# Gate, value and second-layer input products as seven block products over pairs of tiles, with the split weight sums streamed from DRAM

## The chip, the cores and the metric

The kernel runs on one core of a Trainium2 chip. The metric is device time in microseconds (us), the median of three runs: 1217.6 us for the kernel before (1216.77 to 1218.74).

## What is computed

```python
# x: (2, 3008, 256), filt: (1505, 256)
Y = np.fft.rfft(x, axis=1) * (filt_r + 1j * filt_i)[None]
y = np.fft.irfft(Y, n=3008, axis=1).reshape(6016, 256)
# first layer, d_ff = 1536
y = (1 / (1 + np.exp(-(y @ w_gate))) * (y @ w_val)) @ w_out
# second layer, d_ff = 2048
h = y @ w_in
out = (h * (1 / (1 + np.exp(-1.702 * h)))) @ w2_out
```

6016 tokens of 256 numbers go through a Fourier filter along the tokens of each of the two batches and then through two gated layers. All is float32.

## The kernel before

**Front.** The Fourier filter of length 3008 = 64 x 47 is done as matrix products with small cosine and sine matrices: stage A over the input, a transposition through DRAM (`a_scratch`), stage B, a product with the filter (VectorE, ScalarE and GpSimd), stage C, again through DRAM (`c_scratch`), stage D. For batch 0 stages A, B and C stand ahead of everything else; for batch 1 stage A too, and B and C are mixed into later phases (`b_place`, `c_place`). Stage D makes the tokens of one tile, 256 features (two halves k of 128 rows) by up to 512 tokens, from up to seven rows of `d_in`; tile 0 ahead of the layers, the others inside them (`d_place`).

**Layers.** There are 12 tiles, six for each batch: five of 512 tokens and one of 448. A phase is (layer, tile), and `PHASES` sets the order (1,0), (1,1), (2,0), (1,2), (2,1) and so on. The hidden features go in chunks of 128, 12 in layer 1 and 16 in layer 2. Every float32 operand is kept as a high and a low part (type fp32r), and `products` makes a product from three matmuls: high x high, high x low, low x high. TensorE runs for each chunk

- `up1`: gate and value, each over k = 0, 1, so 4 products or 12 matmuls into two of the four banks `pre`; or `up2`: 2 products, 6 matmuls, into one bank
- `down` of the chunk two or three before (`LAG1`, `LAG2`): 2 output halves, 6 matmuls, added up in the banks `acc` over the whole phase

ScalarE takes the sigmoid of a bank (`gate`, line 620), VectorE multiplies it with the value or with itself (line 769), copies the high part into a ring `gh` (line 774) and subtracts for the low part `gl` (line 776). At the second chunk of a phase ScalarE empties `acc` of the phase before (line 636). The result of layer 1 is split into `yh`, `yl`; the result of layer 2 goes to DRAM from GpSimd's queue.

**Weights.** Both layers' weights lie in SBUF for the whole run as high and low parts, `w1h`, `w1l`, `w2h`, `w2l`; they are loaded raw, once, and split by ScalarE (`high_of_w1`, `high_of_w2`) and VectorE (`low_of_w1`, `low_of_w2`) in phases (1,0) and (1,1).

**What sets the order.** The order on each engine is written out by hand; each engine is served in order, and semaphores join them. A wait holds up all that stands behind it on its engine.

## Time and profile before

| | |
|---|---|
| median of three runs | 1217.6 us |
| the profiled execution, own time | 1218.65 us |
| its span (first to last instruction) | 1216.9 us |
| PE (matmuls) busy | 1200.6 us, 99% |
| DVE (VectorE) busy | 706.7 us, 58% |
| ACT (ScalarE) busy | 331.0 us, 27% |
| POOL (GpSimd) busy | 23.5 us, 2% |
| granted TensorE clock, mean | 0.999 of full speed |
| DMA | 63.35 MB, mean 52 GB/s |

The busy times of matmuls are a union over overlapping records: a record of a 512-column matmul lasts about 0.39 us while the next one starts 0.23 us later. What a matmul costs is therefore read from the distance of two starts. The profiled execution's own time is 1.75 us longer than its span and 1.05 us above the median.

### The profile page before, as it was taken

The page shows a single profiled execution, that of the slowest core. Times are in us where ns is not written, and L with a number is a line of the kernel's source. Part 1 is how long each engine was busy: PE and PEld are TensorE (multiplying, and loading weights), DVE is VectorE, ACT ScalarE, POOL GpSimd, SP SyncE. Part 2 cuts the span into 40 slices and gives each one's busy share as a digit, 9 for nine tenths or more (in the row PEclk, how much of TensorE's full clock was granted, in tenths as well). Part 3 has the DMA queues.
Part 4 walks back from the last instruction along what each step waited for, and adds up shares of the span by engine and source line. Part 5 has one row for each costly group of instructions (what it writes and reads, how often), then busy time and mean ns, then how long its engine had stood idle before and what let it go on. Part 6 is the DMA issues. An engine that isn't in the chain of part 4 may idle for free.

```text
span 1216.9 us, 13811 instructions
## 1 busy us (share of the span) xinstructions
PE 1200.6 (99%) x5386; PEld 986.6 (81%) x5386; DVE 706.7 (58%) x1181; ACT 331.0 (27%) x545; POOL 23.5 (2%) x27
## 2 busy tenths in 40 slices
PE   8899999999999999999999999999999999999999
PEld 2368888888888888898888988888888888889888
DVE  0566666546676666667644644654654654664665
ACT  4632332212242243233221221221221221221222
POOL 0400000000000000000000000000000000000000
PEclk9999999999999999999999999999999999999999
DMA  9979002001030032012000100000100000000000
GB/s 374 365 205 309 10 1 72 18 1 23 27 104 27 17 96 61 1 61 63 21 18 1 23 16 1 20 18 1 24 18 1 14 20 1 1 5 13 1 18 16
DMA packets 34064, 63.35 MB, mean 52 GB/s; under 512 B 2736, under 2 KB 22400, under 8 KB 32368
## 3 DMA queue, kind: packets, MB, share of 16 engines
q1 hardware_dynamic: 31824, 56.17, 14.4%
q0 software_dynamic: 1552, 5.70, 1.1%
q8 instruction: 42, 0.69, 0.2%
q10 hardware_dynamic: 624, 0.60, 0.2%
q14 instruction: 22, 0.18, 0.1%
HBM read 43.72 MB, written 18.74 MB: 51 GB/s over the span
## 4 chain that ended last, share of the span: by engine, by line
PE 94%; DMA 4%; ACT 1%; SPq 1%; DVE 0%; issue 0%; POOL 0%; DVEq 0%; ACTq 0%; POOLq 0%
PE pre L902 18%; PE pre L904 18%; PE pre L903 18%; PE acc L902 12%; PE acc L903 12%; PE acc L904 12%; PE fft L875 3%; DMA x_fg<-x_dram 2%; DMA b_main<-a_scratch 1%; ACT pre L552 0%; PE fft L902 0%; PE fft L904 0%; PE fft L903 0%; DMA d_in<-c_scratch 0%; DMA a_scratch<-a_fg 0%; PE pre L830 0%
## 5 line engine op out<-in xcount | busy, mean ns | idle before, releaser
L769 DVE TENSOR_TENSOR sig<-sig,pre 128x512 f32<-128x512 f32 (+1 forms) x336 | 227.1, 676 | 393.2 <-PE pre L904 237.0
L620 ACT ACTIVATE sig<-pre 128x512 f32<-128x512 f32 (+1 forms) x336 | 197.7, 588 | 772.0 <-PE pre L904 728.5
L776 DVE TENSOR_TENSOR gl<-sig,gh 128x512 fp32r<-128x512 f32 (+1 forms) x336 | 228.9, 681 | 11.6
L902 PE MATMUL pre<-xh,w1h 128*128 128x512 f32 (+1 forms) x528 | 203.2, 385 | 0.2 <-DVE xl L749 0.2
L904 PE MATMUL pre<-xh,w1l 128*128 128x512 f32 (+1 forms) x528 | 203.2, 385 | 0.0
L903 PE MATMUL pre<-xl,w1h 128*128 128x512 f32 (+1 forms) x528 | 203.1, 385 | 0.0
L774 DVE CAST gh<-sig 128x512 fp32r<-128x512 f32 (+1 forms) x336 | 141.7, 422 | 35.1 <-DVE sig L769 0.9
L902 PE MATMUL acc<-gh,w2h 128*128 128x512 f32 (+1 forms) x384 | 149.8, 390 | 0.1
L902 PE MATMUL pre<-yh,w2h 128*128 128x512 f32 (+1 forms) x384 | 148.0, 385 | 0.0
L904 PE MATMUL acc<-gh,w2l 128*128 128x512 f32 (+1 forms) x384 | 148.0, 385 | 0.0
L903 PE MATMUL acc<-gl,w2h 128*128 128x512 f32 (+1 forms) x384 | 147.9, 385 | 0.0
L904 PE MATMUL pre<-yh,w2l 128*128 128x512 f32 (+1 forms) x384 | 147.9, 385 | 0.0
L903 PE MATMUL pre<-yl,w2h 128*128 128x512 f32 (+1 forms) x384 | 147.9, 385 | 0.0
L902 PEld LDWEIGHTS pre<-xh,w1h 128*128 128x128 f32 x528 | 99.1, 188 | 18.6 <-issue 0.2
L904 PEld LDWEIGHTS pre<-xh,w1l 128*128 128x128 f32 x528 | 99.1, 188 | 18.3
L903 PEld LDWEIGHTS pre<-xl,w1h 128*128 128x128 f32 x528 | 99.1, 188 | 18.3
L902 PE MATMUL acc<-gh,w1h 128*128 128x512 f32 (+1 forms) x288 | 111.1, 386 | 0.0
L903 PE MATMUL acc<-gl,w1h 128*128 128x512 f32 (+1 forms) x288 | 110.9, 385 | 0.0
L904 PE MATMUL acc<-gh,w1l 128*128 128x512 f32 (+1 forms) x288 | 110.9, 385 | 0.0
L904 PEld LDWEIGHTS acc<-gh,w2l 128*128 128x128 f32 x384 | 72.1, 188 | 13.6
L904 PEld LDWEIGHTS pre<-yh,w2l 128*128 128x128 f32 x384 | 72.1, 188 | 13.6
L902 PEld LDWEIGHTS pre<-yh,w2h 128*128 128x128 f32 x384 | 72.1, 188 | 13.4
(95 smaller groups left out, 942.3 us busy)
## 6 DMA issues: line engine op xcount, KB each, us to landing
x_fg<-x_dram SPq DMA_DIRECT2D x8, 1024.0 KB, 12.5
filt_bg<-filt_dram SPq DMA_DIRECT2D x12, 512.0 KB, 3.8
out_dram<-y_sb POOLq DMA_DIRECT2D x10, 512.0 KB, 3.1
w_raw<-w_dram SPq DMA_DIRECT2D x4, 1024.0 KB, 9.2
d_in<-c_scratch SPq DMA_DIRECT2D x11, 288.0 KB, 4.0
a_scratch<-a_fg SPq DMA_DIRECT2D x16, 192.0 KB, 10.5
filt_fg<-filt_dram SPq DMA_DIRECT2D x3, 1024.0 KB, 12.6
w_raw<-w_dram SPq DMA_DIRECT2D x6, 512.0 KB, 6.4
```

The source lines that it names most:

```text
L620: nc.scalar.activation(sig[:, n % 2, 0:w], pre[:, bank, 0:w], ACT.Sigmoid, scale=scale).then_inc(sig_ready, 1)
L769: nc.vector.tensor_tensor(gated[:, n % 2, 0:w], sig[:, n % 2, 0:w], pre[:, other, 0:w], ALU.mult).then_inc(gated_ready, 1)
L774: nc.vector.tensor_copy(gh[:, n % RING, 0:w], gated[:, n % 2, 0:w]).then_inc(gh_ready, 1)
L776: nc.vector.tensor_tensor(gl[:, n % RING, 0:w], gated[:, n % 2, 0:w], gh[:, n % RING, 0:w].bitcast(F32), ALU.subtract).then_inc(split_read ...
L875: mm = nc.tensor.matmul(fft[:, k, dst:dst + hi - lo], d_in[0:2 * SLOTS, i - i0, k * P:(k + 1) * P], mat_d[:, lo:hi], start=True, stop=True)
L902: nc.tensor.matmul(dst, wh, h, start=start, stop=False)
L903: nc.tensor.matmul(dst, wh, l, start=False, stop=False)
L904: return nc.tensor.matmul(dst, wl, h, start=False, stop=stop)
```

## The change

**Pairs.** Work now goes over six pairs of tiles, (layer, pair). In a batch the pairs are 512 + 512, 512 + 512 and 480 + 480 tokens. A step is one pair with two chunks of hidden features. In layer 1 a pair has 12 steps, in turn gate (kind G) and value (V); in layer 2 eight (U). `STEPS` lists them, 120 in all.

**Seven products.** In a step a 2 x 2 block matrix of weights (feature chunk by k) meets a 2 x 2 block matrix of tokens (k by tile). The eight block products are replaced by seven products of sums of blocks (`PRODUCTS`: weight block, token block, bank), each from three matmuls. Sums of weights are made by GpSimd (`sums_of_w`), sums of tokens by GpSimd (`sums_of_blocks`) or, for the first pair, by VectorE (`sum_of_first`). The four result blocks A, B, C, D come about in three banks of `pre`: product 1 lies in bank 0, ScalarE copies it to bank 1 (`fork`), product 6 is added there; product 5 lies in bank 3, is copied to SBUF (`keep_p5`), and VectorE adds it twice: bank 1 + product 5 into bank 2 (`merge_c`), and later bank 1 + product 5 into `h_d` (`merge_d`). Product 2 is added onto bank 0 (block A), 7 onto bank 1, 3 onto bank 2 (block C), 4 onto bank 1 (block B).

**Down products** are as many as before, 24 matmuls for two chunks and two tiles. They stand between the products of the step after (`down`, `down_item`). `acc` now takes four banks, and `empty_acc` copies two banks at a time.

**High parts** of the gated values are now made by ScalarE (`high_of_gated`) in place of VectorE.

**Weights.** Built once (phases (1,0), (1,1), (2,0)) as seven blocks, high and low, stored to DRAM (`store_up`, `store_down`), and in all later steps loaded again, 0.92 MB for each step and 0.52 MB for each two chunks of down weights, into rings of four places (`load_up`, `load_down`).

**Front.** `EARLY` goes from 16 to 22; `load_d(0)` loads the 11 rows of `d_in` that tiles 0 and 1 need; stage D of both runs ahead of the first step.

The core of the diff:

```diff
-EARLY = 16
+EARLY = 22
...
+UP_RING, DOWN_RING = 4, 4
+PHASES = [(1, 0)] + [ph for p in range(1, PAIRS) for ph in ((1, p), (2, p - 1))] + [(2, PAIRS - 1)]
+SETS = {1: F1C, 2: F2C // 2}
+STEPS = [(ph, g) for ph in PHASES for g in range(SETS[ph[0]])]
...
+PRODUCTS = {1: (0, 0, 0), 5: (4, 2, 3), 6: (5, 5, 1), 2: (2, 1, 0), 7: (1, 4, 1), 3: (6, 3, 2), 4: (3, 6, 1)}
...
+            def sums_of_blocks(s, w, base, done):
+                nc.gpsimd.tensor_tensor(s[:, 4, 0:w], s[:, 3, 0:w], s[:, 2, 0:w], ALU.subtract).then_inc(done, 1)
...
+            def empty_acc(phase, t):
+                act.wait_ge(consumed[(BLOCK_B, BLOCK_C)[t]], fed(last_step(phase) + 1))
...
+                nc.scalar.copy(kept[:, 2 * t:2 * t + 2, 0:w], acc[:, 2 * t:2 * t + 2, 0:w]).then_inc(acc_copied[t], 1)
...
+            def fork(n):
...
+                act.wait_ge(p1_done, n + 1)
+                nc.scalar.copy(pre[:, 1, 0:w], pre[:, 0, 0:w]).then_inc(forked, 1)
+            def keep_p5(n):
...
+                act.wait_ge(p5_done, n + 1)
+                nc.scalar.copy(p5_sb[:, 0:w], pre[:, 3, 0:w]).then_inc(p5_kept, 1)
...
+                fork(n)
+                keep_p5(n)
...
+                if n and kind(n - 1) != "G":
+                    high_of_gated(n - 1, BLOCK_B)
+                if before and g == 3 - layer:
+                    empty_acc(before, 0)
...
+            def merge_c(n):
...
+                dve.wait_ge(p5_kept, n + 1)
+                dve.wait_ge(u1_done, n + 1)
+                nc.vector.tensor_tensor(pre[:, 2, 0:w], pre[:, 1, 0:w], p5_sb[:, 0:w], ALU.add).then_inc(merged_c, 1)
+            def merge_d(n):
...
+                dve.wait_ge(u2_done, n + 1)
+                nc.vector.tensor_tensor(h_d[:, n % 2, 0:w], pre[:, 1, 0:w], p5_sb[:, 0:w], ALU.add).then_inc(merged_d, 1)
...
+                merge_c(n)
...
+                if kind(n) == "G":
+                    merge_d(n)
+                else:
+                    gated(n, BLOCK_A)
+                    merge_d(n)
+                    low_of_gated(n, BLOCK_A)
+                    gated(n, BLOCK_D)
+                    gated(n, BLOCK_C)
+                    gated(n, BLOCK_B)
+                    low_of_gated(n, BLOCK_D)
+                    low_of_gated(n, BLOCK_C)
+                    low_of_gated(n, BLOCK_B)
...
+            stage_d(1, 0)
+            stage_d(0, 0)
+            stage_d(1, 1)
+            stage_d(0, 1)
...
+                if i == 6:
+                    pe.wait_ge(forked, n + 1)
+                if i == 7:
+                    pe.wait_ge(merged_c, n + 1)
+                if i == 4:
+                    pe.wait_ge(merged_d, n + 1)
...
+                else:
+                    product(n, 1)
+                    product(n, 5)
+                    down(n, 0)
+                    product(n, 6)
+                    product(n, 2)
+                    down(n, 1)
+                    product(n, 7)
+                    product(n, 3)
+                    down(n, 2)
+                    job(n)
+                    product(n, 4)
+                    down(n, 3)
```

TensorE before, one chunk of layer 2: three rows (lines 902 to 904) are one product, `yh`, `yl` the tokens, `w2h`, `w2l` the weights, `gh`, `gl` the gated values; in brackets what the first matmul of a product waits for:

```order
L902 MATMUL pre<-yh_62,w2h_55 128x512 [waits gated_ready]
L903 MATMUL pre<-yl_63,w2h_55 128x512
L904 MATMUL pre<-yh_62,w2l_56 128x512
...
L902 MATMUL acc<-gh_60,w2h_55 128x512 [waits split_ready]
L903 MATMUL acc<-gl_61,w2h_55 128x512
L904 MATMUL acc<-gh_60,w2l_56 128x512
...
L902 MATMUL pre<-yh_62,w2h_55 128x512 [waits gated_ready]
```

TensorE now, from the second step of phase (2,0): products 5, 6, 2 and 7 (`area0`, `ups`) and between them down products (`ring0`, `downs`); lines 1332 to 1334 are one product, of which mostly the first is shown:

```order
L1332 MATMUL pre<-area0_57,ups_53 128x512 [waits p5_kept]
...
L1332 MATMUL acc<-ring0_67,downs_54 128x512 [waits split_ready,acc_copied1]
...
L1332 MATMUL pre<-area0_57,ups_53 128x512 [waits forked]
L1333 MATMUL pre<-area0_57,ups_53 128x512
L1334 MATMUL pre<-area0_57,ups_53 128x512
L1332 MATMUL acc<-ring0_67,downs_54 128x512 [waits split_ready,acc_copied0]
...
L1332 MATMUL pre<-area0_57,ups_53 128x512
...
L1332 MATMUL pre<-area0_57,ups_53 128x512 [waits merged_c]
```

The down products have moved in between the products of the step. Product 6 waits for `fork`, product 7 for `merge_c`, and the third down product of this step for `acc_copied0`, ScalarE's copy of the second pair of `acc` banks.

ScalarE before, at the same place of the program (phase (2,0), around its second chunk); line 636 is the copy that empties `acc`, 620 the sigmoid, 591 and 643 high parts of tokens, 556 of a matrix of stage B:

```order
L636 COPY y_sb_64<-acc 128x1024 [waits y_ready,consumed]
L620 ACTIVATE sig_59<-pre 128x512 [waits pre_ready,split_ready] x8
L591 CAST xh_57<-fft 128x512 [waits d_done,val_ready]
...
L643 CAST yh_62<-y_sb_64 128x1024 [waits y_copied,pre_ready]
...
L556 CAST mat_bh_73<-mats_52 128x128
```

ScalarE now, the start of the second step of (2,0); 949 is `fork`, 957 `keep_p5`, 982 the high part of a gated block, 920 `empty_acc`, 860 and 865 high parts of weights, 972 a sigmoid:

```order
L949 COPY pre<-pre 128x512 [waits p1_done,gated_ready]
L957 COPY p5_sb_56<-pre 128x512 [waits p5_done,merged_d]
L982 CAST ring0_67<-sig_58 128x512 [waits consumed3,gated_ready]
L920 COPY ys_69<-acc 128x1024 [waits y_ready,consumed3]
L860 CAST ups_53<-ups_raw_80 128x896 [waits w_sums]
L865 CAST downs_54<-downs_raw_81 128x512 [waits draw_loaded1]
L972 ACTIVATE sig_58<-pre 128x512 [waits out_a,split_ready]
```

The copy that `acc_copied0` counts stands behind `keep_p5` and behind a high part, and each of those behind what it waits for.

VectorE before, one chunk of layer 1 in a phase with batch 1's stages (lines 698, 706, 717, 722 are theirs); lines 769, 774 and 776 stand in this order for every chunk:

```order
L698 SCALAR_TENSOR_TENSOR swap_bg_67<-swap_bg_67,swap_sign_50,filt_bg_65 128x256 x2
L706 TENSOR_TENSOR prod_bg_68<-prod_bg_68,swap_bg_67 128x512 [waits cross_ready,direct_ready]
L769 TENSOR_TENSOR sig_59<-sig_59,pre 128x512 [waits sig_ready,val_ready]
L774 CAST gh_60<-sig_59 128x512 [waits gated_ready,consumed]
L776 TENSOR_TENSOR gl_61<-sig_59,gh_60 128x512 [waits gh_ready]
L717 TENSOR_TENSOR bl_bg_76<-b_bg_66,bh_bg_70 128x512 [waits bh_ready]
L722 TENSOR_TENSOR prodl_bg_78<-prod_bg_68,prodh_bg_77 128x512 [waits prodh_ready]
```

VectorE now, from a step V of a 480-token pair into the step G behind it; 1169 is `merge_c`, 1179 `merge_d`, 1193 a gated block, 1199 its low part, 1147 a low part of layer 2's tokens, 1098 and 1093 of batch 1's stages:

```order
L1169 TENSOR_TENSOR pre<-pre,p5_sb_56 128x480 [waits u1_done,p5_kept,sig_ready]
L1147 TENSOR_TENSOR area0_57<-ys_69,area0_57 128x512 [waits y_high]
L1098 TENSOR_TENSOR prodl_bg_76<-prod_bg_62,prodh_bg_75 128x512 [waits prodh_ready]
L1193 TENSOR_TENSOR sig_58<-sig_58,pre 128x480 [waits out_a,sig_ready]
L1179 TENSOR_TENSOR h_d_55<-pre,p5_sb_56 128x480 [waits u2_done,gated_ready]
L1199 TENSOR_TENSOR ring0_67<-sig_58,ring0_67 128x480 [waits gh_ready]
L1193 TENSOR_TENSOR sig_58<-sig_58,h_d_55 128x480 [waits merged_d,sig_ready]
L1193 TENSOR_TENSOR sig_58<-sig_58,pre 128x480 [waits out_c,sig_ready]
L1193 TENSOR_TENSOR sig_58<-sig_58,pre 128x480 [waits out_b,sig_ready]
L1199 TENSOR_TENSOR ring0_67<-sig_58,ring0_67 128x480 [waits gh_ready] x3
L1169 TENSOR_TENSOR pre<-pre,p5_sb_56 128x480 [waits u1_done,p5_kept,gated_ready]
```

The copies to high parts (line 774) are gone. `merge_c` of the step G stands behind the last low part of the step V, which waits for ScalarE's high part (`gh_ready`), and that one stands behind ScalarE's `keep_p5` of the step G.

## Rows read from the trace of the kernel before

**Rows 1.** Windows: length, busy us (count) by engine, clock, DMA share, GB/s
```profile
80.00:100.00 20.00, 20.00 (x96) 16.77 (x95) 15.27 (x23) 7.32 (x11) 0.00 (x0) 1.00 0.87 255
900.00:1000.00 100.00, 100.00 (x457) 83.34 (x456) 54.34 (x90) 22.19 (x35) 1.37 (x2) 1.00 0.04 11
```

**Rows 2.** What PE waited for: us in total, times, longest
```profile
PE acc L838 <- DMA b_main<-a_scratch: 4.7, 3, 3.1
...
PE pre L902 <- DVE xl L749: 0.2, 1, 0.2
```

**Rows 3.** Timeline of PE: start, duration, instruction, idle before and releaser
```profile
37.71 2.40 PE L838 MATMUL acc<-b_main,mats 128*128 128x512 f32 x4 [3.08 <-DMA b_main<-a_scratch]
...
70.07 1.88 PE L896 MATMUL acc<-mats 128*128 128x512 f32 x4
72.56 2.87 PE L875 MATMUL fft<-mats,d_in 96*128 96x94 f32 x24 [0.61 <-DMA d_in<-c_scratch]
75.58 0.47 PE L902 MATMUL pre<-xh,w1h 128*128 128x512 f32 x1 [0.15 <-DVE xl L749]
...
83.84 0.39 PE L902 MATMUL acc<-gh,w1h 128*128 128x512 f32 x1
...
87.92 0.39 PE L902 MATMUL acc<-gh,w1h 128*128 128x512 f32 x1
...
97.34 0.47 PE L902 MATMUL acc<-gh,w1h 128*128 128x512 f32 x1
```

**Rows 4.** Timeline near the end, 448-column matmuls, PE and ACT
```profile
1189.10 0.36 PE L902 MATMUL acc<-gh,w2h 128*128 128x448 f32 x1
...
1191.53 0.36 PE L902 MATMUL acc<-gh,w2h 128*128 128x448 f32 x1
...
1213.56 0.37 PE L904 MATMUL acc<-gh,w2l 128*128 128x448 f32 x1
...
1213.96 0.53 ACT L677 COPY y_sb<-acc 128x448 f32<-128x448 f32 x1 [1.24 <-PE acc L904]
```

**Rows 5.** VectorE by line and form: count, busy us, mean ns, idle before
```profile
L776 DVE TENSOR_TENSOR gl<-sig,gh 128x512 fp32r<-128x512 f32 x280 | 193.9, 692 | 9.7
L769 DVE TENSOR_TENSOR sig<-sig,pre 128x512 f32<-128x512 f32 x280 | 192.3, 687 | 338.9 <-PE pre L904 204.8 <-ACT sig L620 134.2
...
L737 DVE TENSOR_TENSOR w1l<-w_raw,w1h 128x1024 fp32r<-128x1024 f32 x6 | 7.3, 1222 | 3.9 <-ACT w1h L577 2.5 <-POOL fft_work L519 1.4
```

**Rows 6.** ScalarE by line
```profile
L620 ACT ACTIVATE sig<-pre 128x512 f32<-128x512 f32 (+1 forms) x336 | 197.7, 588 | 772.0 <-PE pre L904 728.5 <-DVE gl L776 43.5
L636 ACT COPY y_sb<-acc 128x1024 f32<-128x1024 f32 (+1 forms) x23 | 23.0, 1001 | 43.4 <-PE acc L904 43.4
...
L562 ACT CAST bh_bg<-b_bg 128x512 fp32r<-128x512 f32 x12 | 7.3, 610 | 0.0
...
L552 ACT COPY pre<-acc 64x512 f32<-64x512 f32 x16 | 8.9, 558 | 6.9 <-PE acc L838 5.7 <-DVE fft_work L698 0.7
```

**Rows 7.** GpSimd by line
```profile
L519 POOL TENSOR_TENSOR fft_work<-fft_work 128x512 f32<-128x512 f32 x12 | 15.2, 1268 | 48.2 <-DVE fft_work L698 48.1
```

**Rows 8.** Chain that ended last: start us, us, engine, what
```profile
67.50 5.02 DMA d_in<-c_scratch
72.56 1.55 PE fft L875 x12
74.13 0.59 ACT xh L591
74.74 0.70 DVE xl L749
```

**Rows 9.** Windows in the front, columns as in Rows 1
```profile
54.00:56.00 2.00, 2.00 (x6) 0.76 (x4) 1.76 (x5) 1.91 (x4) 1.09 (x2) 1.00 1.08 419
38.00:40.00 2.00, 2.00 (x5) 0.77 (x5) 0.00 (x0) 1.04 (x2) 0.00 (x0) 0.79 0.94 289
40.00:42.00 2.00, 1.82 (x3) 0.24 (x1) 1.79 (x4) 1.33 (x4) 0.16 (x1) 0.50 1.02 354
```

**Rows 10.** Page, DMA issues: count, KB each, us to landing
```profile
x_fg<-x_dram SPq DMA_DIRECT2D x8, 1024.0 KB, 12.5
filt_bg<-filt_dram SPq DMA_DIRECT2D x12, 512.0 KB, 3.8
```

More of the change, by code:

```diff
@@ new lines, in last_step, with kind, scored, fed @@
+def last_step(phase):
+    return first_step(phase) + SETS[phase[0]] - 1
+def kind(n):
+    (layer, p), g = STEPS[n]
+    return "U" if layer == 2 else "GV"[g % 2]
+def scored(n):
+    return sum(kind(i) != "V" for i in range(n))
+def fed(n):
+    return sum(kind(i) != "G" for i in range(n))
+FED = [n for n in range(len(STEPS)) if kind(n) != "G"]
+def feed_phase(q):
+    return STEPS[FED[q]][0]
+def first_feed(q):
+    return q == 0 or feed_phase(q - 1) != feed_phase(q)
+def last_feed(q):
+    return q == len(FED) - 1 or feed_phase(q + 1) != feed_phase(q)
@@ new lines, in feed_pair, with feed_order, down_item, streamed @@
+def feed_pair(q):
+    return q - fed(first_step(feed_phase(q)))
+def feed_order(q):
+    return (BLOCK_D, BLOCK_A, BLOCK_C, BLOCK_B) if first_feed(q) else (BLOCK_A, BLOCK_D, BLOCK_C, BLOCK_B)
+def down_item(n, i):
+    q = fed(n) - 1
+    if q < 0:
+        return None
+    if kind(n) == "V":
+        i += 4
+    return q, feed_order(q)[i // 2], i % 2
+def streamed(n):
+    return sum(i not in BUILT and i % UP_RING == n % UP_RING for i in range(n + 1))
+def built(n):
+    return BUILT.index(n)
@@ L446, in _ @@
                 load_filt(p)
-            load_w1(0)
+            for n in range(2):
+                load_up(n)
             for p in range(len(C_PIECES)):
```

1036 lines of the change are left out of this document (645 added, 391 removed).

## The prediction

> **What bounds the kernel now.** I read the busy times by window first, then TensorE's waits, its timeline, the rows of the helping engines, the chain of waits, and last the DMA rows.
>
> In the windows the reader is to see a full PE column (20.00 of 20 us, 100.00 of 100) at granted clock 1.00 [rows 1]. Busy is no proof that matmuls follow each other closely, so the waits come next: the longest are in the front, on transfers, and past the first matmul of the layers (0.2 us) none is listed [rows 2]. The timeline gives the price of a matmul. From 83.84 to 87.92 us lie 18 matmuls of 512 columns, 0.2267 us each; 0.2267 us held beside 255 GB/s of DMA [rows 1, 3]. Near the end 12 of 448 columns take 2.43 us, 0.2025 each [rows 4]. The layers start at 75.58 us and the last matmul starts at 1213.56 [rows 3, 4]. Before, a tile has 12 x 18 + 16 x 12 = 408 matmuls of layers; ten tiles at 512 and two at 448 give 4080 x 0.2267 + 816 x 0.2025 = 1090.2 us. The other 48 us are batch 1's stages B and C (72 matmuls, 16.3 us) and stage D of eleven tiles. So TensorE bounds the layers with nothing to spare, and a saved matmul is worth its spacing, until a wait appears.
>
> VectorE and ScalarE have room: 54.34 and 22.19 us of 100 [rows 1]. Only how fast they answer can matter.
>
> **The seven products.** A pair has 12 x 21 + 6 x 24 = 396 matmuls in layer 1 and 8 x 45 = 360 in layer 2, 756 where two tiles had 816; six pairs save 360. At 480 columns I take the middle of the two spacings, 0.2146 us. Then 3024 x 0.2267 + 1512 x 0.2146 = 1010.0 us: **-80.2 us**.
>
> The Trainium skill, "TensorE: Matmul & The Clock Gate", section "Back-to-back issue gap", gives columns / 2.4 + 2.5 ns, 215.8 ns at 512 columns. The trace has 226.7, so it does not agree; by the page's spacing the saving would be some 4 us less.
>
> **Stage D.** The new tile bounds cut it into 160 matmuls in place of 148. Tile 0's twelve take 2.87 us, 0.24 each [rows 3]: **+2.6** (1 to 2.9).
>
> **The first load of d_in.** It takes 5.02 us now, ahead of stage D [rows 8]. Each half grows from 6 to 11 rows, 288 to 528 KB, and the first step needs both tiles. In full proportion that is +4.2, for a fixed latency 0; I take **+2.5**.
>
> **Steps 0 and 1.** Let stage D start at 0. Its four units of 1.44 us end at 5.75 (tile 1's part is moved, not added). Then everything waits on a chain in which each link is a VectorE operation (0.69) or a ScalarE one (0.59), passed on within 0.02 to 0.15 us [rows 5, 6, 8]. VectorE: low part of block 0 until 4.35, sum 2 until 5.1; ScalarE's high part; VectorE's low part until 6.5; sum 5 until 7.2, high, low until 8.6. ScalarE serves in order: high 5 ends at 7.9, `fork` 8.55, `keep_p5` 9.2, high 1 at 9.8. VectorE waits for it (low 1 until 10.55), then `merge_c` 11.3, sum 4 and its parts 13.4, low 3 at 14.1, sum 6 at 14.8, `merge_d` 15.5, low 6 at 16.3. So the products start at 5.75, 6.6, 8.7, 10.65, 13.5, 14.2 and 16.4 and end at 17.05, where 21 matmuls need 4.8 from 5.75: **+6.5**. Step 1 has no down products either; `fork` stands behind ScalarE's high parts of weights and four sigmoids (19.4), `merge_d` behind a low part of 896 columns: **+2.3**. The wait of 0.15 us before 75.58 is all that this place cost before.
>
> **A usual step.** A product of three matmuls is 0.68 us (u) and is finished 0.17 us after the next one starts, as a record lasts 0.39. Between product 1 and 6 lie product 5 and a down product (2 u, in layer 2 3 u): `fork` needs 0.17 + 0.6 and fits. Between 6 and 7 lie as many, between 7 and 4 too: `merge_d` fits. VectorE has 12 operations for a G and a V (8.2 us of 15 at 0.69), ScalarE 12; a U has 10 and 10 in 10.2 us. With the low and high parts of tokens 12 of 10.2 us: 8.3. It fits. VectorE's copies to high parts go to ScalarE; that gains nothing, since TensorE waited for none of them [rows 2].
>
> *The handoff from V to G* is the tight one. Count from the end of product 4 of V. Product 5 of G is done at 3 u + 0.17 = 2.21; `keep_p5` ends at 2.82; the high part of block B (line 562's kind, 0.61) at 3.35; its low part at 4.08; `merge_c` at 4.7 (back to back operations overlap by 0.08); product 7 may start at 7 u = 4.76. With 0.05 to 0.14 for the handover [rows 6, 8] and 0.08 for a restarted first matmul (0.47 against 0.39, rows 3) I take 0.1 for each of 30 handoffs: **+3**. Product 7 and all TensorE work are queued behind it. The trace has no VectorE write to PSUM; nearest are 0.69 with a PSUM input and 1.22 at twice the size [rows 5], so 0 to 0.6 for each handoff, 0 to 18 us; I take the row of equal size.
>
> *Emptying acc in layer 2.* In the second step of each of the six phases (2, p), the third down product stands right behind product 6. It needs the second copy of `acc` (1.00 us, rows 6), and that stands on ScalarE behind `keep_p5` and a high part. From the end of product 5: 0.2 + 0.55 + 0.5 + 1.0 = 2.2 us, while TensorE arrives after 2 u = 1.36. With handover and restart 1.1 x 6 = **+6.5** (5 to 7). In layer 1 the same copy is needed four products after product 5's end and is in time. Before, `down` of a new phase came so late that no such wait is listed.
>
> *Phases that build weights.* Parts of 896 columns (about 1 us) stand between `merge_c` and `merge_d`. In (1,0) the steps V with parts of tokens are late by 0.6, those of G by 0.25, the one with two parts by 1.3: 3.5; (1,1) 0.5; (2,0) 1.5: **+5.5** (0 to 10).
>
> *Weights from DRAM.* G and V together need 2 x 0.92 + 0.52 MB in 15 us, 157 GB/s, U 1.44 MB in 10.2, 141 GB/s; the front moves 419 [rows 9]. A load is issued three steps ahead, 22 us; 512 KB land in 3.8 us alone and 1024 KB in 12.5 in a crowd [rows 10]. Hidden: 0 (either row).
>
> **Tail.** The last 24 down products wait about 1 us for the last low parts, where 0.4 us were lost. **+0.6**. Copy and store as before.
>
> **Sum.** -80.2 + 2.6 + 2.5 + 8.8 + 3 + 6.5 + 5.5 + 0.6 = -50.7 us. From the profiled execution's own 1218.65 that is 1168; its median lies 1.05 lower, so I predict 1167 us.
>
> **Rivals.**
>
> *A. The steps are clean.* All handoffs and weight parts fit; steps 0 and 1 and the acc copies hold. -80.2 + 2.6 + 1 + 8 + 5 gives 1154, without the acc waits 1149. For: 45 idle us in 100 on VectorE [rows 1]. Against: the acc wait follows from orders alone. Chance 0.15.
>
> *B. The handoffs are dearer.* VectorE's writes to PSUM take 1.2 us: 0.5 x 30 = +15. And the clock falls in steps 0 and 1, where TensorE works 40% of the time: after the gap of 3.08 us [rows 3] the clock was 0.79, then 0.50, i.e. 1.2 GHz [rows 9]; the 14 products of the two steps at twice 0.68 give up to +7. Together 1181 to 1190. Against: one gap here is 2 to 3 us, the waits of the front were of like size and most of it ran at 1.00. Chance 0.18. The Trainium skill, "TensorE: Matmul & The Clock Gate", section "What's actually happening", says that the slow clock is the default and activity releases it; rows 9 agree.
>
> *C. GpSimd holds up VectorE.* GpSimd now makes 44 sums of token blocks, 1.27 us each [rows 7], while VectorE reads two SBUF inputs for low parts. If each blocked VectorE for half its length, 44 x 0.63 = 28 us, of which U's slack of 0.7 us takes most: +5 to +25, so 1172 to 1192. No row shows GpSimd beside such an operation, so none decides it. Chance 0.05. The Trainium skill, "SBUF — State Buffer", section "Who interferes with whom", has this rule: a VectorE instruction with two SBUF inputs and a GpSimd one that reads SBUF exclude each other for a whole instruction.
>
> *D. Slower: the weight stream.* If SP's queue gave one load after another at the crowded 10 to 12 us, a step G or V of 7.5 us could not be fed. It decides where the rate falls short so far that a step takes 0.43 us more (51 us over 119 steps), near 149 GB/s in layer 1; at 12.5 us for each of 66 layer-1 steps it would be +330. For: stores and loads share one queue, and a store's landing gates a load. Against: 419 GB/s in the same rows. Price at 130 GB/s: 60 steps by 1.6 us, 1264. Chance 0.04.
>
> That the change doesn't do what it says is excluded by its order: 4536 matmuls of layers.
>
> **How the numbers follow.** The forecast as summed, 1156 to 1180, has 0.58; A 0.15, B 0.18, C 0.05, D 0.04. The range 1149 to 1190 leaves out D, the upper end of C and of a doubled B, and a little below A, together under 0.2. A measurement of this kernel tells 0.2% (2.4 us) from no change. Faster takes A, B, C and the forecast, less a margin of 0.02 for chains I have not followed: 0.94. Same 0.01, slower 0.05.
>
> **What would show it.** Spacing 0.227 us in a stretch without waits; the first product after stage D and a first step of 11 us; PE waits on ScalarE's copy of `acc`, six of about 1 us; many small waits on `merge_c` in steps G; waits on `merge_d` in (1,0); no waits on `ups` or `downs` loads; clock 1.00 past step 1. The prediction is wrong if a step of a late phase takes much more than 33 or 45 spacings, if a load of weights is waited for, or if VectorE's operations show gaps behind GpSimd's sums.

## The result, and the profile after

The changed kernel takes 1204.65 us (median of 4 runs, 1203.48 to 1205.72), the kernel before 1217.71 us beside it (1216.77 to 1218.74): ratio 0.9892, 95% interval 0.9875 to 0.9909. It is 13 us faster. 1167 was predicted and 1149 to 1190 allowed: the sign was right, the size and the range were wrong. Three quarters of the expected gain are missing, and the question of the experiments is where they are.

The page of the changed kernel, its share of busy times and its DMA issues (count, KB each, median us to landing):

```profile
PE 1147.7 (95%) x5026; PEld 914.7 (76%) x5026; DVE 735.2 (61%) x1151; ACT 681.9 (57%) x1205; POOL 132.5 (11%) x150
...
ups<-up_scratch SPq DMA_DIRECT2D x100, 896.0 KB, 4.7
downs<-down_scratch SPq DMA_DIRECT2D x70, 512.0 KB, 5.2
```

TensorE's union of records is 95% of a span of 1203.6 us. The 896 KB loads of seven-block weights land in 4.7 us, the 512 KB ones in 5.2. Neither name appears among TensorE's waits (us in total, times, longest), which answer to [rows 2]:

```profile
PE pre L1332 <- DVE h_d L1179: 17.0, 7, 12.6
PE acc L1332 <- DVE ring L1199: 8.1, 8, 1.7
PE pre L1332 <- DVE area L1135: 4.3, 4, 1.7
PE pre L1332 <- DVE prod_bg L1067: 4.2, 12, 0.9
PE acc L1332 <- ACT ys L920: 3.9, 5, 0.8
```

Before, one line of the layers stood here with 0.2 us; now a single wait has 12.6 us, and four further kinds come to more than 20. TensorE's timeline, for [rows 3, 4]:

```profile
74.56 5.55 PE L1304 MATMUL acc<-mats,d_in 96*128 96x52 f32 x48 [1.19 <-DMA d_in<-c_scratch]
79.94 0.48 PE L1332 MATMUL pre<-area,ups 128*128 128x512 f32 x1
...
117.66 0.80 PE L1332 MATMUL pre<-area,ups 128*128 128x512 f32 x1 [12.57 <-DVE h_d L1179]
...
603.84 0.39 PE L1333 MATMUL pre<-area,ups 128*128 128x512 f32 x1
...
612.00 0.39 PE L1333 MATMUL pre<-area,ups 128*128 128x512 f32 x1
...
1197.20 0.37 PE L1332 MATMUL acc<-ring,downs 128*128 128x480 f32 x1
...
1199.80 0.37 PE L1332 MATMUL acc<-ring,downs 128*128 128x480 f32 x1
...
1200.24 0.37 PE L1334 MATMUL acc<-ring,downs 128*128 128x480 f32 x1
```

The layers start at 79.94 us (75.58 before) and the last matmul at 1200.24 (1213.56 before). From 603.84 to 612.00 lie 36 matmuls, 0.2267 each: the price of a 512-column matmul is unchanged while the DMA engines move 253 GB/s in the same stretch. From 1197.20 to 1199.80 lie 12 of 480 columns, 0.2167 each.

One more place has to be looked at closely, since the list of waits does not show it. The handoff from V to G at a late step, `merge_c` (L1169) and the product 7 that needs it:

```profile
617.86 0.69 DVE L1169 TENSOR_TENSOR pre<-pre,p_sb 128x512 f32<-128x512 f32 x1
...
618.61 0.50 PE L1332 MATMUL pre<-area,ups 128*128 128x512 f32 x1
618.95 0.39 PE L1333 MATMUL pre<-area,ups 128*128 128x512 f32 x1
```

`merge_c` ends at 618.55. Product 7 starts 0.26 us after the matmul ahead of it, where 0.2267 is usual, its record lasts 0.50 us and the next matmul starts 0.34 us later. This first matmul was held back and restarted, which costs 0.15 us here although no idle time is listed. In 28 of the 30 steps G behind a V it is so, and the 30 together lose 3.9 us.

**The ledger.** All distances from one matmul's start to the next, less 0.2267 us (512 columns), 0.2146 (480) or 0.2025 (448), give what was lost in the layers: 63.0 us more than before. 360 matmuls fewer are worth the forecast 80.2. The 63.0 are 55 long distances (48.8 us, before 0.3), 102 restarts of some 0.1 us (9.8, before 2.1), and drift of a few hundredths (7.5, before 0.7, 3.3 of it the true spacing at 480 columns). The long distances are the waits and the matmuls at 1.2 GHz. Of the restarts 42 are the first matmul after a long wait (3.8 us), 28 are the handoffs just shown (3.1), 19 follow a matmul of stage B, C or D (1.7; such places had nearly all of the 2.1 before), 13 lie elsewhere (1.2). The first line of the table is a count of matmuls at the spacings of the forecast, not a difference that was measured by itself; at 0.2167 for 480 columns it would be 77, and the 3.3 between stand under drift.

| Item | predicted | measured |
|---|---|---|
| 360 matmuls fewer | -80.2 | -80.2 |
| first load of d_in | +2.5 | +2.0 |
| stage D, all tiles | +2.6 | +0.6 |
| steps 0 and 1 | +8.8 | +6.9 |
| V to G handoffs, thirty | +3 | +3.9 |
| copies of `acc` in layer 2, six | +6.5 | +5.7 |
| late `merge_d` where weights are built | +5.5 | +4.7 |
| step 2: raw weights late, and 1.2 GHz after it | 0 | +15.4 |
| first `down` of a phase of layer 2, six | 0 | +7.3 |
| product 5 after stage B's matmuls, twelve | 0 | +6.1 |
| first `down` on the values of step 1, small waits | 0 | +1.8 |
| end | +0.6 | +1.0 |
| other restarts, most behind a long wait | 0 | +4.3 |
| other drift | 0 | +6.0 |
| sum | -50.7 | -14.5 |

The last matmul starts 13.3 us earlier than before; 1.2 us stay unassigned.

### The profile page after: what moved, and what is told of

It is laid out like the page before. It is cut to its first block, busy times and chain, and to the rows that moved or that the text cites. A ratio compares the mean times of both kernels' runs of the same rounds, so it can differ in the third digit from the quotient of the medians.

```text
span 1203.6 us, 15207 instructions
## 1 busy us (share of the span) xinstructions
PE 1147.7 (95%) x5026; PEld 914.7 (76%) x5026; DVE 735.2 (61%) x1151; ACT 681.9 (57%) x1205; POOL 132.5 (11%) x150
## 4 chain that ended last, share of the span: by engine, by line
PE 79%; DMA 6%; DVE 5%; ACT 4%; SPq 3%; issue 3%; POOL 0%; DVEq 0%; ACTq 0%; POOLq 0%
PE pre L1332 15%; PE pre L1334 14%; PE pre L1333 14%; PE acc L1332 11%; PE acc L1334 11%; PE acc L1333 11%; PE pre L1304 2%; SPq L578 2%; DMA x_fg<-x_dram 2%; DVE sig L1193 1%; DMA d_in<-c_scratch 1%; ACT swap_bg L836 1%; DMA b_main<-a_scratch 1%; ACT ring L982 1%; DMA up_scratch<-ups 1%
## 5 line engine op out<-in xcount | busy, mean ns | idle before, releaser
L1332 PE MATMUL pre<-area,ups 128*128 128x512 f32 (+1 forms) x840 | 332.9, 396 | 26.7 <-DVE h_d L1179 17.0
L1333 PE MATMUL pre<-area,ups 128*128 128x512 f32 (+1 forms) x840 | 325.2, 387 | 0.0
L1334 PE MATMUL pre<-area,ups 128*128 128x512 f32 (+1 forms) x840 | 325.2, 387 | 0.0
L982 ACT CAST ring<-sig 128x512 fp32r<-128x512 f32 (+1 forms) x336 | 204.9, 612 | 195.4 <-DVE sig L1193 195.4
L1199 DVE TENSOR_TENSOR ring<-sig,ring 128x512 fp32r<-128x512 f32 (+1 forms) x336 | 229.0, 702 | 122.2 <-ACT ring L982 119.5
L1332 PE MATMUL acc<-ring,downs 128*128 128x512 f32 (+1 forms) x672 | 261.1, 389 | 12.8 <-DVE ring L1199 8.1
L1334 PE MATMUL acc<-ring,downs 128*128 128x512 f32 (+1 forms) x672 | 259.7, 387 | 0.0
L1333 PE MATMUL acc<-ring,downs 128*128 128x512 f32 (+1 forms) x672 | 259.5, 386 | 0.0
L1332 PEld LDWEIGHTS pre<-area,ups 128*128 128x128 f32 x840 | 158.0, 188 | 76.4 <-DVE h_d L1179 21.1
L1334 PEld LDWEIGHTS pre<-area,ups 128*128 128x128 f32 x840 | 158.1, 188 | 30.8
L1333 PEld LDWEIGHTS pre<-area,ups 128*128 128x128 f32 x840 | 158.2, 188 | 27.7
L1169 DVE TENSOR_TENSOR pre<-pre,p_sb 128x512 f32<-128x512 f32 (+1 forms) x120 | 82.0, 683 | 126.6 <-PE pre L1334 126.6
L1332 PEld LDWEIGHTS acc<-ring,downs 128*128 128x128 f32 x672 | 126.4, 188 | 43.0 <-issue 11.9
L1334 PEld LDWEIGHTS acc<-ring,downs 128*128 128x128 f32 x672 | 126.2, 188 | 24.6
L1333 PEld LDWEIGHTS acc<-ring,downs 128*128 128x128 f32 x672 | 126.3, 188 | 23.9
L949 ACT COPY pre<-pre 128x512 f32<-128x512 f32 (+1 forms) x120 | 67.4, 562 | 63.3 <-PE pre L1334 60.4
L957 ACT COPY p_sb<-pre 128x512 f32<-128x512 f32 (+1 forms) x120 | 69.3, 578 | 57.2 <-PE pre L1334 51.7
L1179 DVE TENSOR_TENSOR h_d<-pre,p_sb 128x512 f32<-128x512 f32 (+1 forms) x120 | 81.3, 677 | 24.9 <-PE pre L1334 21.8
## 6 DMA issues: line engine op xcount, KB each, us to landing
x_fg<-x_dram SPq DMA_DIRECT2D x8, 1024.0 KB, 12.7
```

The costliest lines, as they stand in the source:

```text
L949: nc.scalar.copy(pre[:, 1, 0:w], pre[:, 0, 0:w]).then_inc(forked, 1)
L957: nc.scalar.copy(p5_sb[:, 0:w], pre[:, 3, 0:w]).then_inc(p5_kept, 1)
L982: nc.scalar.copy(ring(q, pos)[0][:, 0:w], sig[:, pos, 0:w]).then_inc(gh_ready, 1)
L1169: nc.vector.tensor_tensor(pre[:, 2, 0:w], pre[:, 1, 0:w], p5_sb[:, 0:w], ALU.add).then_inc(merged_c, 1)
L1179: nc.vector.tensor_tensor(h_d[:, n % 2, 0:w], pre[:, 1, 0:w], p5_sb[:, 0:w], ALU.add).then_inc(merged_d, 1)
L1199: nc.vector.tensor_tensor(low[:, 0:w], sig[:, pos, 0:w], high[:, 0:w].bitcast(F32), ALU.subtract).then_inc(split_ready, 1)
```

## Experiments

All times are in us, with the lowest and highest run. The kernel before took 1217.6, 1217.7 or 1217.65 beside all but the last pair, 1218.8 beside that. The unaltered changed kernel was run again as a base:

> The changed kernel itself, unaltered, beside the others on one chip: 1203 to 1206 us by every theory. What it tells is how much the long wait in the front (12.6 us in the first profile, 8.9 to 10.5 in three kernels with the same front) differs from execution to execution.

It took 1203.66 (1202.17 to 1205.0), ratio 0.9885 (0.9868 to 0.9901). Its wait in step 2 was 11.2 us; across executions with an unaltered front this wait was 8.9 to 13.3. Part of this spread has a name: in six of the thirteen traces of the changed kernel and its variants TensorE ran at 1.2 GHz through most of stage D, came to its first product at 80.8 to 82.3 us instead of 78.4 to 79.9, and where the wait in step 2 was left in place it was then shorter, 8.3 to 10.5 us against 11.2 to 13.3. Two kernels are therefore compared by their runs and, within a trace, from the matmul after this wait to the last matmul, which leaves the front out. For the changed kernel that stretch is 1082.6 and, in the second trace, 1081.7 us.

**The wait in step 2.** The chain of waits before it (start, us, what):

```profile
84.83 5.90 SPq L578
...
94.39 1.64 SPq L607
...
97.08 8.52 DMA up_scratch<-ups
...
105.69 6.19 DMA ups_raw<-w_dram
...
113.91 0.95 ACT ups L860
...
117.00 0.61 DVE h_d L1179
```

Read backwards: TensorE waits for `merge_d`, which stands on VectorE behind the low parts of step 4's weights. These wait for ScalarE's high parts, those for GpSimd's sums, those for the raw load issued at 105.69. That load had to follow a store of built weights (97.08 to 105.60), and the store stood on SyncE behind four stores of batch 1's intermediate (L578, 3.1 MB), which occupied its queue from 72.65 to 94.28. The windows show the rate (length, busy us of five engines, granted clock, DMA share, GB/s):

```profile
76.00:86.00 10.00, 7.70 (x50) 5.86 (x48) 5.16 (x8) 4.42 (x8) 2.61 (x7) 1.00 0.92 272
92.00:98.00 6.00, 4.91 (x19) 3.14 (x18) 4.08 (x6) 2.62 (x5) 0.00 (x0) 1.00 0.86 237
104.00:110.00 6.00, 1.09 (x5) 0.56 (x3) 0.00 (x0) 0.00 (x0) 0.00 (x0) 0.93 1.01 407
110.00:116.00 6.00, 0.00 (x0) 0.00 (x0) 1.12 (x1) 1.95 (x3) 2.95 (x6) 0.50 0.44 154
116.00:122.00 6.00, 4.34 (x10) 3.50 (x11) 1.61 (x3) 1.75 (x4) 1.77 (x3) 0.50 0.75 284
122.00:140.00 18.00, 18.00 (x92) 15.08 (x92) 10.53 (x15) 9.97 (x17) 4.67 (x8) 0.98 0.41 159
...
1000.00:1100.00 100.00, 98.23 (x437) 81.50 (x436) 63.38 (x101) 56.72 (x101) 5.26 (x4) 1.00 0.43 149
```

Over the whole time of these stores (72 to 94 us) the DMA engines were 91% busy at 272 GB/s, in a part of it (86 to 92 us) 76% at 237; 407 GB/s were moved once others followed. From 104 to 110 us VectorE, ScalarE and GpSimd do nothing at all. The clock was 0.50 from 110 to 122 us, and the matmuls after the wait lie 0.43 apart. The last row, late in the layers, answers to the second of [rows 1]: VectorE and ScalarE have gone from 54.34 and 22.19 us of 100 to 63.38 and 56.72.

The first test moves the two stores of built weights ahead, and the stores of batch 1 behind the raw load of step 4.

```diff
@@ SyncE, front
+            for n in range(2):
+                store_up(n)
...
-            store_a1(0, 2 * GAP1)
...
-            store_a1(2 * GAP1, NH)
...
-            for n in range(2):
-                store_up(n)
@@ SyncE, in the loop, after the raw load of step 4
+                if n == 0:
+                    store_a1(0, 2 * GAP1)
+                    store_a1(2 * GAP1, NH)
```

> Changed kernel (1204.65 us), with SyncE's order altered in the front: the first two blocks of weight sums are stored ahead of the rest of c_scratch, and the 3 MB of batch 1's stage A go to DRAM only behind the load of the fifth step's raw weights. Theory 1 (the wait of 12.7 us at 105 us, and 2.6 us of slow clock behind it, come from that raw load standing behind 9.8 MB in one queue that moves them at about 250 GB/s): the wait falls to under 3 us and the time to 1189 to 1194. Rival (the wait comes from GpSimd's sums or from the steps' own chain): it stays over 10 us and the time within 1202 to 1206.

It took 1203.0 (1201.5 to 1205.34), ratio 0.9882 (0.9867 to 0.9896): no gain. The timeline and chain of this kernel tell why:

```profile
107.13 0.50 PE L1334 MATMUL pre<-area,ups 128*128 128x512 f32 x1 [2.51 <-DVE h_d L1181]
124.23 0.80 PE L1334 MATMUL pre<-area,ups 128*128 128x512 f32 x1 [7.83 <-DVE h_d L1181]
...
98.88 5.29 SPq L578
104.21 2.40 SPq L578
...
109.75 9.13 DMA ups_raw<-w_dram
```

Step 2's wait fell from 12.6 to 2.51, so its cause was right, while the time expected from it, 1189 to 1194, did not come. The stores now held the queue from 95.63 to 106.61, and the raw load of step 5, issued behind them, took 9.13 us from 109.75 on: 7.83 us of waiting in step 3. The wait moved one step on.

Two ways round this. One issues the raw loads of steps 4 to 11 from GpSimd's queue, beside the early stores:

```diff
@@ GpSimd, in the loop
...
+                if 4 <= n + UP_RING < 12:
+                    raw_up(n + UP_RING)
```

> The front order of the kernel with early stores of weight sums, and the raw weights of steps 4 to 11 loaded from GpSimd's queue. There the wait of step 2 fell from 12.6 to 2.5 us and one of 7.8 us came in step 3, where the sixth step's raw weights stand behind batch 1's stores in SyncE's queue. Theory 1 (it is the place in SyncE's queue): both waits fall under 1.5 us and the time is 10 to 14 us under the unaltered kernel. Rival (the DMA engines as a whole are full at 250 to 400 GB/s, whichever queue asks): a wait of 5 us or more stays in step 2 or 3.

1201.53 (1199.66 to 1201.93), ratio 0.9861 (0.9847 to 0.9876). The waits of steps 2 and 3 are gone, 1.14 us is the longest left there, so it was the place in SyncE's queue and not the DMA engines as a whole. Yet of the 10 to 14 us that this should have gained only 2 to 3 came; most is given back later. The chain of this kernel, and the matmul that it ends in:

```profile
154.87 0.72 POOL ups_raw L810
155.62 1.32 POOL xs L783
...
160.40 1.60 POOL xs L789
161.99 0.43 POOL ups_raw L774
...
168.94 0.79 PE L1349 MATMUL pre<-area,ups 128*128 128x512 f32 x1 [5.08 <-DVE h_d L1196]
```

GpSimd serves in order. The DMA issue (L810) waited for a free place, and the four sums of tokens and the sums of weights stood behind it: 5.08 us at 168.94, after 2.17 at 161.53. The clock fell to 1.2 GHz behind the 5.08 us, and also behind the 1.14 us in step 3; the matmuls at that clock cost some 4 us more. A queue was relieved, and another engine's order took its place.

The other splits batch 1's stores over two places, 1.2 MB behind the raw load of step 4 and 1.9 MB behind that of step 5:

```diff
...
+                if n == 0:
+                    store_a1(2 * GAP1, NH, a1b_stored)
+                if n == 1:
+                    store_a1(0, 2 * GAP1, a1_stored)
```

> The same early stores, with batch 1's stores cut in two: 1.2 MB behind the raw load of step 4, 1.9 MB behind that of step 5. Theory 1 (what stands ahead of each raw load decides): the waits of steps 2 and 3 are under 2.5 and 3 us, 7 to 12 us less than the unaltered kernel. Rival (a fixed amount of data has to pass by then, so that a wait only moves on): a wait of over 5 us in step 4 or 5 and less than 3 us gained.

1197.84 (1195.57 to 1200.76), ratio 0.9835 (0.9816 to 0.9855): 6 to 7 us faster than the changed kernel. The longest of these waits is 1.92 us. The gain is just short of the 7 to 12 expected. This trace is one of the six with a slow stage D: the clock was 0.51 from 76 to 86 us and again 0.57 from 89 to 93, in step 0, and the first product came at 82.03. From there to the last matmul it took 1108.2 us, where the two traces of the changed kernel took 1120.3 and 1118.0: 10 to 12 us less, of which the late start gives back 2 to 3. Without the wait in step 2 nothing hides such a start any more. What decides between a fast and a slow stage D was not found.

**The first `down` of a phase of layer 2.** The timeline of the changed kernel around one of them, with the copy of `acc` (L920) ahead of it:

```profile
503.23 0.95 ACT L920 COPY ys<-acc 128x960 f32<-128x960 f32 x1
...
504.71 0.69 DVE L1193 TENSOR_TENSOR sig<-sig,pre 128x512 f32<-128x512 f32 x1 [1.44 <-ACT sig L972]
505.31 1.29 DVE L1199 TENSOR_TENSOR ring<-sig,ring 128x512 fp32r<-128x512 f32 x2
...
506.15 0.47 PE L1332 MATMUL acc<-ring,downs 128*128 128x512 f32 x1 [1.02 <-DVE ring L1199]
```

ScalarE does the copy before the last sigmoid, VectorE waits 1.44 us for that sigmoid, and the low part of block D, which the first `down` needs, stands behind the product that it feeds. The test puts this low part ahead, in the first step of these six phases alone:

```diff
+                    if kind(n) == "U" and g == 0:
+                        low_of_gated(n, BLOCK_D)
                     gated(n, BLOCK_B)
-                    low_of_gated(n, BLOCK_D)
+                    if not (kind(n) == "U" and g == 0):
+                        low_of_gated(n, BLOCK_D)
```

> Changed kernel, VectorE alone reordered: in the first step of each layer-2 phase the low part of block D is made ahead of the product with block B's sigmoid. Theory 1 (the first down product of a layer-2 phase waits 1.0 to 1.8 us because that low part stands behind a sigmoid that stands behind a 1.0 us copy of acc): six waits go, 6 to 7.5 us less, 1197.5 to 1199. Rival (the wait hides another one behind it, the copy of acc that follows two microseconds later): the later wait grows by as much as the first falls, and the time stays within 2 us of 1204.65.

1196.39 (1195.53 to 1197.79), ratio 0.9827 (0.9812 to 0.9841). In its trace the kind has shrunk from eight waits and 8.1 us to

```profile
PE acc L1335 <- DVE ring L1199: 1.7, 2, 0.9
```

and the stretch behind step 2 is 1074.5 us, 7.2 to 8.1 less. Six waits of 7.3 us were on the path in full.

**The copies of `acc`.** The test gives the first copy back its place after `fork` of step 1, which frees ScalarE for the second in time:

```diff
+                if before and layer == 2 and g == 1:
+                    empty_acc(before, 0)
...
-                if before and g == 3 - layer:
+                if before and layer == 1 and g == 2:
```

> Changed kernel, ScalarE alone reordered: in the second step of each layer-2 phase the second copy of acc stands between fork and keep_p5 instead of behind a high part. Theory 1: the six waits of 0.9 to 1.0 us for it go, 5 to 6 us less, 1198.5 to 1200. Rival (keep_p5 comes 0.3 us later and merge_c behind it): product 7 waits in the same steps, gain under 3 us.

1198.71 (1196.85 to 1199.98), ratio 0.9844 (0.9829 to 0.9858). No wait on the copies of `acc` is left, and the stretch is 1076.4, 5.3 to 6.2 less, against 5.7 in the ledger.

**Product 5 after stage B.** It writes the bank that stage B's matmuls filled and that VectorE still reads. The timeline of the changed kernel at one of twelve such places:

```profile
295.79 0.69 DVE L1067 TENSOR_TENSOR prod_bg<-pre,filt_bg 128x512 f32<-128x512 f32 x1 [2.55 <-ACT swap_bg L836]
...
296.62 0.47 PE L1332 MATMUL pre<-area,ups 128*128 128x512 f32 x1 [0.86 <-DVE prod_bg L1067]
```

The test puts a `down` product ahead of it in these twelve steps:

```diff
+                    if n and b_place(*STEPS[n - 1]) is not None:
+                        down(n, 0)
+                        product(n, 5)
+                    else:
+                        product(n, 5)
+                        down(n, 0)
```

> Changed kernel, TensorE alone reordered: in the 12 steps V behind a stage B product 5 and the first down product change places, so that bank 3 is asked for 0.68 us later. Theory 1 (bank 3 is still being read by VectorE for 0.3 to 0.9 us): the 12 waits, 6.1 us in sum, go except for the two long ones, 4 to 6 us less, 1199 to 1201. Rival (keep_p5 and merge_c come later by as much and product 7 waits): within 1.5 us of 1204.65.

1198.04 (1196.9 to 1199.15), ratio 0.9836 (0.982 to 0.9853). The twelve waits on `prod_bg`, 4.2 us, have shrunk to one of 0.2, and the stretch is 1076.3, 5.4 to 6.3 less.

**How much room the handoff has.** The prediction charged 0.1 us for each of 30 V to G handoffs, and the changed kernel loses 0.13 in each (3.9 us), without one of them in its list of waits. If `merge_c` is really the last to arrive there, a longer `keep_p5` must show in full. The test doubles ScalarE's copy of product 5 in every step:

```diff
...
+                nc.scalar.copy(dup_sb[:, 0:w], pre[:, 3, 0:w])
                 nc.scalar.copy(p5_sb[:, 0:w], pre[:, 3, 0:w]).then_inc(p5_kept, 1)
```

> Changed kernel with each keep_p5 copy done twice (a second copy of 0.58 us into a spare tile ahead of it). Theory 1, as predicted (merge_c of a step G behind a step V has no slack): product 7 waits by about 0.5 us in each of 30 steps G, 13 to 20 us more. Rival (the handoff has at least 0.4 us of slack, which is why no wait showed): under 4 us more in steps G, and all told under 8 us more.

1227.86 (1225.92 to 1229.36), ratio 1.008 (1.0065 to 1.0095), 24 us slower than the changed kernel. The waits show:

```profile
PE pre L1336 <- DVE pre L1173: 14.4, 38, 0.8
...
PE acc L1336 <- ACT ys L921: 5.1, 4, 1.3
```

All 30 handoffs now wait visibly, and 8 other products 7 with them: 38 waits on `merge_c` of 0.4 us in the mean. With their restarts the 30 lose 19.1 us in place of 3.9, 0.5 us more in each, where the extra copy takes some 0.57. The chain of the prediction is the right one, and it has no slack. The rest of the 24 us are the other products 7 (some 5 us) and the copies of `acc`, which stand behind the doubled copy too (some 2).

**GpSimd beside VectorE.** The next kernel has 44 more GpSimd subtractions ahead of the sums of tokens:

```diff
+                more(xs, pair_width(p))
                 sums_of_blocks(xs, pair_width(p), 4 * p, x_sums)
...
+                more(ys, pair_width(p))
                 sums_of_blocks(ys, pair_width(p), 4 * p, y_sums)
```

> Changed kernel with GpSimd's sums of token blocks doubled: 44 more operations of 512 or 480 columns into a spare tile, ahead of the real ones. Theory (GpSimd's sums cost the path nothing, since they fall into steps of layer 2 with slack): within 2 us of 1204. Rival C of the prediction (GpSimd and VectorE shut each other out, and TensorE pays): low parts on VectorE grow well over their mean of 702 ns beside the sums, and the time rises by 5 us or more.

1215.2 (1213.3 to 1217.29), ratio 0.9978 (0.9969 to 0.9987): 11 us slower, and the expectation of no cost was wrong. GpSimd and VectorE in this kernel:

```profile
368.10 6.13 POOL L791 TENSOR_TENSOR dup_sb<-xs 128x480 f32<-128x480 f32 x4 [6.88 <-ACT xs L900]
374.18 2.08 POOL L777 TENSOR_TENSOR xs<-xs 128x480 f32<-128x480 f32 x1
...
375.10 1.71 DVE L1129 TENSOR_TENSOR downs<-downs_raw,downs 128x512 fp32r<-128x512 f32 x1
376.73 1.66 DVE L1154 TENSOR_TENSOR area<-xs,area 128x480 fp32r<-128x480 f32 x1
378.31 0.67 DVE L1206 TENSOR_TENSOR sig<-sig,pre 128x512 f32<-128x512 f32 x1
```

Beside GpSimd's subtractions two VectorE operations take 1.71 and 1.66 us, whose usual time is 0.68 and 0.65. The one after them takes 0.67: it reads `pre`, which lies in PSUM. VectorE was busy 758.7 us in place of 735.2 for the same instructions. But the extra subtractions also made the sums some 6 us late (368.10 to 374.18 here), so two causes were open. Two kernels tell them apart. One has the extra subtractions behind the sums:

> The changed kernel with 44 more GpSimd subtractions (a spare tile minus itself, 4 per pair of tiles) put BEHIND the four sums of a pair of x or y, so they delay none of these sums. With the same number of subtractions ahead of the sums the kernel became 11 us slower, and its VectorE was busy 23.5 us longer (758.7 against 735.2) for the same instructions. Theory (VectorE is held up): a GpSimd subtraction of two tiles in SBUF holds up a VectorE instruction with both inputs in SBUF that runs at the same time; then the cost stays, since it is the overlap that counts: 5 to 12 us slower than the changed kernel (1209 to 1216 us), and VectorE's high-low subtractions beside GpSimd's take 1.0 to 1.8 us in place of 0.69, those that read PSUM 0.68 as ever. Rival (late sums): the 11 us came from the sums of x arriving 5.8 us later; then this kernel is within 2 us of the changed one (1202 to 1206 us).

1211.95 (1210.48 to 1214.01), ratio 0.9946 (0.9932 to 0.9959), where the changed kernel had 0.9892 and 0.9885. Its step-2 wait was 9.6 us, so the stretch behind it is the better measure: 1089.6, 7.1 to 7.9 more, against 11.8 to 12.7 for the kernel ahead. VectorE was busy 753.1 us; of the 128x512 records that lie for at least half under one of GpSimd's, `sig<-sig,h_d` took 1.53 us in the mean of 7 and `sig<-sig,pre` 0.68 in the mean of 23 (alone 0.69 and 0.68). So the larger part of the cost is VectorE held up. Part of the price is the clock. In this trace one wait on `merge_d` has grown to 1.85 us (376.77), with VectorE busy for 4.92 and GpSimd for 4.76 of the 5 us ahead of it (372 to 377), and TensorE ran at 1.2 GHz behind it, in the middle of the layers (columns as above):

```profile
377.00:380.00 3.00, 3.00 (x8) 2.34 (x8) 2.42 (x4) 2.31 (x5) 0.42 (x1) 0.50 0.26 56
```

Eight matmuls at 0.43 us each add 1.6 us to the wait. For the kernel with the subtractions ahead some 5 us are left. A wait of 1.3 us for a load of `d_in` in its trace, with some 1.5 us lost at 1.2 GHz behind it (548.6 to 552), is one part; the late sums and the further 5.6 us by which VectorE was busy there are the others, and the runs don't part these. The other makes the 44 sums of the changed kernel copies with one input; it leaves out the sums of tokens and of y:

```diff
-                nc.gpsimd.tensor_tensor(s[:, 4, 0:w], s[:, 3, 0:w], s[:, 2, 0:w], ALU.subtract).then_inc(done, 1)
+                nc.gpsimd.tensor_copy(s[:, 4, 0:w], s[:, 3, 0:w]).then_inc(done, 1)
...
```

> The changed kernel with the four GpSimd subtractions of a pair of x or y made into copies of one of their operands (the sums are left out, so y is not what the reference gives). GpSimd then has one input in SBUF in these 44 instructions; the sums of the weights stay as they are. Theory (VectorE is held up by GpSimd instructions with two inputs): VectorE's instructions beside the copies take their usual 0.69 us, VectorE is busy about 8 to 15 us less in total, and the kernel is 1 to 5 us faster than the changed one (1199 to 1203 us); the step-2 wait of 9 to 13 us stays, since it comes from the raw weights. Rival (any GpSimd work holds VectorE up, or none does): no difference (1202.5 to 1205.5 us).

1203.21 (1202.18 to 1203.57), ratio 0.9874 (0.986 to 0.9887), and the stretch is 1081.5 against 1081.7 and 1082.6. VectorE was busy 721.5 us, 14 less, within the 8 to 15 expected; the time did not follow, and the interval overlaps that of the changed kernel, so neither a gain of 1 us nor its absence is shown. GpSimd's copies also took 0.58 to 0.93 us in place of 1.2 to 1.6, so the run doesn't tell one input from a shorter operation. In the changed kernel the 14 us of held-up VectorE fall almost wholly into its idle time; 18 us on top of them (753.1 against 735.2) cost 7 to 8.

**All four repairs together.** Split stores, the early low part, the early copy of `acc` and the late product 5:

> All four corrections at once: early stores of weight sums with batch 1's stores in two parts, block D's low part first in the first step of each layer-2 phase, the copy of acc behind fork, product 5 behind the down product in the 12 steps after a stage B. Theory 1 (the four waits are independent): their gains add up, 6 + 6.5 + 5.5 + 5.5 us, 1179 to 1183. Rival (a wait taken away uncovers the next one): 1185 or more.

1177.58 (1176.64 to 1179.24, 5 runs), ratio 0.967 (0.9657 to 0.9683), 26 to 27 us faster than the changed kernel, and somewhat faster than either expectation. One by one the repairs gave 6 to 7, 7 to 8, 5 to 6 and 6 to 7, together 24 to 28. Its windows late in the layers, and what TensorE still waits for:

```profile
1000.00:1100.00 100.00, 100.00 (x445) 83.16 (x444) 68.27 (x106) 60.66 (x107) 5.25 (x4) 1.00 0.41 146
```

```profile
PE pre L1341 <- DVE h_d L1185: 9.0, 7, 2.5
```

```profile
118.30 0.50 PE L1341 MATMUL pre<-area,ups 128*128 128x512 f32 x1 [2.50 <-DVE h_d L1185]
```

The changed kernel had 98.23 of 100 us there. Behind the wait of 2.50 us TensorE again ran at 1.2 GHz, from 119.1 to 122.5 us. What remains is what the prediction had counted (steps 0 and 1, weight building: most of 19.8 us of waits) and what it had in part: 84 restarts (8.4 us) and drift (7.2), 15.6 us where the kernel before had 2.8. Of these 12.8 us more the handoffs (counted as 3) are about 4. The rest, some 9 us, is the main part of the 10.6 us between this kernel and 1167.

## Why the prediction was wrong

**The step that failed is "Weights from DRAM ... Hidden: 0 (either row)".** It asked whether the steady stream is fed, and that it is: no load of `ups` or `downs` is waited for, at 5 us to land and three steps of lead. It did not follow the raw loads of the building phase through SyncE's queue, where they stand behind built weights, which stand behind 3.1 MB of batch 1's stores. And it took the rate of the front, 419 GB/s [rows 9], while the row for this very stretch had 255 GB/s at a DMA share of 0.87 [rows 1]: at that rate the engines had little time left. The price is 12.7 us and 2.7 at the slow clock. That `merge_d` stood behind a low part of weights was in the text, and it was priced at 1 us, as if the weights were there.

**"It fits", for a usual step.** VectorE's 12 operations were added up and compared with the length of the step. The order among them was not followed where a phase of layer 2 begins, nor the bank that stage B fills. Two waits were missed so, 7.3 and 6.1 us. The first follows from the same list as the `acc` copy that was priced: the term asked only who waits for the copy, not who stands behind it on ScalarE.

**Restarts and drift** were charged in the handoff and at the `acc` copies, and nowhere else: 4.3 and 6.0 us remain beside the handoffs. TensorE had 24 restarts before and has 102 now; 42 of them only follow a long wait and would have gone with it, so this is mostly the price of the waits that were missed. Where the drift beyond the 480-column spacing comes from was not tried. For 480 columns the middle of the two spacings gave 0.2146; it is 0.2167, 3.3 us over 1512 matmuls. The row to take lies nearer to 512 columns than to the mean.

**What held.** 360 matmuls fewer are worth 77 to 80 us; the first d_in load (2.5, measured 2.0); steps 0 and 1 (8.8, 6.9); the `acc` copies (6.5, 5.7, and 5.3 to 6.2 when they stood earlier); late `merge_d` where weights are built (5.5, 4.7); the tail (0.6, 1.0). Stage D was put too high (2.6, 0.6): the 160 matmuls take 32.2 us where the 148 took 31.6. The handoff was right in its order and nearly in its size (3, 3.9): its count gave 4.70 against 4.76, a fit by 0.06 us with 0.1 to pay for handover and restart, and the trace has 0.13, no visible wait but a restart in 28 of 30. Doubling `keep_p5` shows that nothing is over.

**The rivals.** B had the clock right in kind: TensorE fell to 1.2 GHz. In the changed kernel's own trace it fell in a wait that B did not have, and not in steps 0 and 1, whose windows show 1.00 in spite of waits up to 1.7 us. But in six of the thirteen traces step 0 did run in part at 1.2 GHz, after a stage D at that clock (in the split kernel 0.57 from 89 to 93 us). Steps 0 and 1 together then lost, restarts included, mostly 8.5 us in place of 8.1, since their waits took most of it up; B had allowed 7. Its dearer PSUM writes are excluded: `pre<-pre,p_sb` took 0.69 us. C's mechanism is real and its chance of 0.05 was too low for the mechanism, but its price in the changed kernel is some 2 us at most, by the kernel with copies. The Trainium skill, "SBUF — State Buffer", section "Who interferes with whom", says that a VectorE instruction with two SBUF inputs contends with a GpSimd one that reads SBUF, and that one with at most one such input, outside VectorE's two-port modes, does not. With this the traces agree, 1.53 us against 0.68 beside GpSimd. D's steady shortage did not come; its place was right for one phase only.

## To carry to other kernels

Follow each late transfer back through its queue to what was issued ahead of it, and price the queue by the rate of the same stretch, not by the best rate of the profile. Where a step takes a place on an engine, ask both who waits for it and who stands behind it, in each kind of step that begins or ends a phase. A path that is full to within 0.1 us will lose in small waits that neither a sum of busy times nor the list of waits shows: look at the distance from the held matmul to the next one. Here the gains of the repairs added up; each of the waits was on TensorE, the engine that bounds the kernel.
